# Attention unrolled in couples of units, two heads side by side in the array, and half of a weight product set between the turns

### Which function is being tuned?

```python
# q, k, v: (2, 8, 768, 64); n_global = 8, n_local = 96; all float32
scores = scale * np.matmul(q, k.transpose(0, 1, 3, 2))
scores = np.where(keep, scores - slopes * dist, -1e9)   # keep: first n_global keys, and the last n_local
scores = scores - np.max(scores, axis=-1, keepdims=True)
a = np.exp(scores)
a = a / (np.sum(a, axis=-1, keepdims=True) + 1e-09)
x = np.matmul(a, v)                                     # -> (1536, 512)
for e in range(4):
    h = np.maximum(x @ w1[e], 0.0)
    out += p[:, e:e + 1] * (h @ w2[e])
y = ((out @ m1) * (out @ m2) @ w3) @ w_out
```

### Which lines change?

Scores of the two heads of a unit now lie in rows 0 to 63 and 64 to 127 of the array and go to separate PSUM banks; the product with v gives each head 64 columns of the array. Units go in couples, all 24 couples unrolled; PE's semaphore for scores counts couples. Bias and maximum are one DVE instruction per head (it makes the negated score and its minimum), and DVE adds and inverts the sums of a couple at once. The copy out of PSUM of every odd unit moves from ACT to DVE. Four units instead of three share one output bank. Four of the fold's eight output tiles are made inside the first 16 turns, one step (three matmuls) behind the product and one between the transposes. The bias tables are built between pieces of the fold's low halves.

```diff
+    def later_step(self, pe, m):
+        f, g = self.WIDE + m // KF, m % KF
+        if g == 0:
+            pe.wait_ge(self.mt_lo, f)
+            pe.wait_ge(self.staged, f)
+        last = self.step(f, g, f, g * P)
+        if g == KF - 1:
+            last.then_inc(self.product, 1)
...
+    def bias_of(self, dve, h):
+        nc = self.nc
+        dist, keep = self.tmp[7][:, :], self.tmp[8][:, :]
+        nc.vector.scalar_tensor_tensor(self.bias_w[:, h * WIN:(h + 1) * WIN], dist[:, 0:WIN], -SLOPES[h] / SCALE,
+                                       keep[:, 0:WIN], ALU.mult, ALU.add)
+        nc.vector.scalar_tensor_tensor(self.bias_0[:, h * P:(h + 1) * P], dist[:, WIN:CELLS], -SLOPES[h] / SCALE,
+                                       keep[:, WIN:CELLS], ALU.mult, ALU.add).then_inc(self.bias_ready, 1)
...
-        self.q = [sb(f"q{s}", [D, 2 * S]) for s in range(B)]
-        self.k = [sb(f"k{s}", [D, 2 * KE]) for s in range(B)]
...
+        self.q = [sb(f"q{s}", [P, S]) for s in range(2)]
+        self.k = [sb(f"k{s}", [P, KE]) for s in range(2)]
+        self.v = [sb(f"v{s}", [P, VT * P]) for s in range(2)]
...
+    def scores_of(self, u, h):
+        return self.ps_s[2 * (u // 2 % 2) + h][:, u % 2 * WIN:u % 2 * WIN + self.width(u)]
+
+    def load(self, sp, seg):
+        s, rows = seg % 2, slice(seg * P, (seg + 1) * P)
+        if seg >= 2:
+            sp.wait_ge(self.scored, (seg - 1) * UPP // 2)
+        sp.dma_start(self.q[s][:, :], self.q2[rows, :]).then_inc(self.qk_loaded[s], 16)
+        sp.dma_start(self.k[s][:, :], self.k2[rows, :]).then_inc(self.qk_loaded[s], 16)
+        if seg >= 2:
+            sp.wait_ge(self.attended, (seg - 1) * UPP)
+        sp.dma_start(self.v[s][:, :], self.v2[rows, :]).then_inc(self.v_loaded[s], 16)
...
+    def exponentials(self, act, u):
+        w, r = self.width(u), u % 2 * 2
+        act.wait_ge(self.maxed, u + 1)
         for h in range(2):
-            cols = self.pr[n % NS][:, h * w:(h + 1) * w]
-            last = self.nc.scalar.activation(cols, cols, ACT.Exp, bias=self.nmax[n % NS][:, h:h + 1],
-                                             accum_out=self.den[n % NS][:, h:h + 1])
+            cols = self.pr[u % NS][:, h * w:(h + 1) * w]
+            last = self.nc.scalar.activation(cols, cols, ACT.Exp, bias=self.nmax[u // 2 % 2][:, r + h:r + h + 1],
+                                             scale=-1.0, accum_out=self.den[u // 2 % 2][:, r + h:r + h + 1])
         last.then_inc(self.exped, 1)
...
+    def scalar(self, act, c):
+        nc, u = self.nc, 2 * c + 2
+        if 0 <= u - 1 < UNITS and u % PER_OUT == 0:
+            act.wait_ge(self.attended, u)
+            nc.scalar.activation(self.out_of(self.xh, u // PER_OUT - 1), self.ps_o[:, :],
+                                 ACT.Copy).then_inc(self.x_high, 1)
+        if u + 2 < UNITS:
+            self.exponentials(act, u + 2)
+        if 0 <= u < UNITS:
+            w = 2 * self.width(u)
+            if u >= 2:
+                act.wait_ge(self.attended, u - 1)
             act.wait_ge(self.turned, u + 1)
...
+            nc.scalar.activation(self.pt[0][:, 0:w], self.ps_t[0][:, 0:w], ACT.Copy).then_inc(self.even_copied, 1)
+        if u + 3 < UNITS:
+            self.exponentials(act, u + 3)
...
-            nc.vector.scalar_tensor_tensor(out, self.ps_s[n % NB][:, 0:2 * w], SCALE,
-                                           table[:, bass.ds(it * 2 * w, 2 * w)],
-                                           ALU.mult, ALU.add).then_inc(self.biased, 1)
-            dve.wait_ge(self.biased, u + 1)
-            nc.vector.tensor_reduce(self.nmax[n % NS][:, :], out.rearrange("p (h k) -> p h k", h=2), AX_X, ALU.max,
-                                    negate=True).then_inc(self.maxed, 1)
...
+    def bias_and_max(self, dve, u):
+        w, r, head = self.width(u), u % 2 * 2, u // UPP // 2 * 2
+        table = self.setup.bias_w if u % UPP else self.setup.bias_0
+        dve.wait_ge(self.scored, u // 2 + 1)
+        if u >= NS:
+            dve.wait_ge(self.turned, u - NS + 1)
+        for h in range(2):
+            last = self.nc.vector.tensor_tensor_reduce(
+                self.pr[u % NS][:, h * w:(h + 1) * w], self.scores_of(u, h),
+                table[:, (head + h) * w:(head + h + 1) * w], -SCALE, BIG, ALU.add, ALU.min,
+                self.nmax[u // 2 % 2][:, r + h:r + h + 1])
+        last.then_inc(self.maxed, 1)
...
+        nc, u = self.nc, 2 * c + 2
+        if 0 <= u < UNITS:
+            den = self.den[u // 2 % 2][:, :]
+            dve.wait_ge(self.exped, u + 2)
             nc.vector.tensor_scalar(den, den, 1e-9, None, ALU.add).then_inc(self.summed, 1)
...
+            dve.wait_ge(self.summed, u // 2 + 1)
+            nc.vector.reciprocal(self.rden[u // 2 % 2][:, :], den).then_inc(self.inverted, 1)
+        if 0 <= u - 1 < UNITS and u % PER_OUT == 0:
+            g = u // PER_OUT - 1
+            dve.wait_ge(self.x_high, g + 1)
+            nc.vector.tensor_tensor(self.out_of(self.xl, g), self.ps_o[:, :], self.out_of(self.xh, g).bitcast(F32),
+                                    ALU.subtract).then_inc(self.x_low, 1)
+        for v in (u + 2, u + 3):
+            if v < UNITS:
+                self.bias_and_max(dve, v)
+        if 0 <= u + 1 < UNITS:
+            if u + 1 >= 2:
+                dve.wait_ge(self.attended, u)
+            dve.wait_ge(self.turned, u + 2)
+            nc.vector.tensor_copy(self.pt[1][:, :], self.ps_t[1][:, :]).then_inc(self.odd_copied, 1)
...
+    def scores(self, pe, c):
+        if c >= 2:
+            pe.wait_ge(self.maxed, 2 * c - 2)
+        for u in (2 * c, 2 * c + 1):
+            seg, i = divmod(u, UPP)
+            s = seg % 2
+            key0 = P + (i - 1) * WIN if i else 0
+            if i == 0:
+                pe.wait_ge(self.qk_loaded[s], 32 * (seg // 2 + 1))
+            for h in range(2):
+                head = slice(h * D, (h + 1) * D)
+                last = self.nc.tensor.matmul(self.scores_of(u, h), self.q[s][head, i * P:(i + 1) * P],
+                                             self.k[s][head, key0:key0 + self.width(u)], start=True, stop=True)
         last.then_inc(self.scored, 1)
...
-            for m, (h, c, t) in enumerate(todo):
-                col = (h * len(tiles) + c) * P
-                last = nc.tensor.matmul(out, self.v[s][:, t * VW + D * (h + 1):t * VW + D * (h + 1) + P],
-                                        self.pt[n % 2][:, col:col + P], start=m == 0, stop=m == len(todo) - 1)
...
+        tiles = [QT + i - 1, i] if i else [0]
+        for m, t in enumerate(tiles):
+            for h in range(2):
+                col = (h * len(tiles) + m) * P
+                out = self.ps_o[h * D:(h + 1) * D, u % PER_OUT * P:(u % PER_OUT + 1) * P]
+                last = self.nc.tensor.matmul(out, self.v[s][:, t * P + D * h:t * P + D * (h + 1)],
+                                             self.pt[u % 2][:, col:col + P], start=m == 0, stop=m == len(tiles) - 1)
+        last.then_inc(self.attended, 1)
+
+    def tensor(self, pe, c, between):
+        u = 2 * c + 2
+        if c + 2 < COUPLES:
+            self.scores(pe, c + 2)
+        if 0 <= u - 1 < UNITS:
+            self.attend(pe, u - 1)
+        between(0)
+        if 0 <= u < UNITS:
+            self.turn_over(pe, u)
+            between(1)
+            self.turn_over(pe, u + 1)
+            self.attend(pe, u)
...
+        turns = range(-2, COUPLES)
+        STEPS_A_TURN = 2
+        FOLD_TURNS = KF // STEPS_A_TURN
+        folded_by = fold.STEPS // STEPS_A_TURN
...
+                for c in turns:
+                    if 0 < c <= folded_by and c % FOLD_TURNS == 0:
+                        f = fold.WIDE + c // FOLD_TURNS - 1
+                        fold.store(act, f)
+                        if f + 2 < KF:
+                            fold.high_tile(act, f + 2)
+                    windows.scalar(act, c)
+                    if 0 <= c - folded_by - 1 < EARLY:
+                        dense.weight_high(act, 0, c - folded_by - 1, first=True)
...
-                for n in range(NB):
-                    windows.scores(pe, 0, n)
-                fold.output_tile(pe, KF - 1)
-                windows.tensor(pe, lambda: pe.wait_ge(fold.staged, KF))
+                for c in turns:
+                    def between(m, c=c):
+                        if 0 <= c < folded_by:
+                            fold.later_step(pe, STEPS_A_TURN * c + m)
+
+                    windows.tensor(pe, c, between)
+                pe.wait_ge(windows.x_low, UNITS // PER_OUT)
             with pe.Else():
-                fold.output_tile(pe, KF - 1)
+                for m in range(fold.STEPS):
```

More of the change, by code:

```diff
@@ L43 @@
 NEG = 1.0e9
+BIG = 3.0e38
 UP = 4
@@ L59, in __init__ @@
     def __init__(self, start, end):
-        self.at, self.end, self.low = start, end, start
+        self.at, self.end = start, end
     def __call__(self, nc, name, shape, dt=F32):
@@ L154, in first_loads, with load_tile @@
             wo(s)
```

(198 more changed lines are left out.)

251 lines of the change are left out of this document (48 added, 203 removed).

### What does the profiler show before the change?

One profiled execution on the slowest core, in us unless ns is written; L12 is line 12 of the kernel. 1 busy time (PEld: TensorE's weight loads), 2 busy tenths in 40 slices (PEclk: granted clock), 3 DMA queues, 4 the chain that ended last, 5 costly groups with the idle time before them and its releaser, 6 DMA issues.

```text
span 906.3 us, 14305 instructions
## 1 busy us (share of the span) xinstructions
PE 894.7 (99%) x5062; PEld 852.1 (94%) x5062; DVE 249.8 (28%) x524; ACT 257.6 (28%) x578; POOL 338.9 (37%) x319
## 2 busy tenths in 40 slices
PE   8998999999999999999999999999999999999998
PEld 6877878899999999999999999999999999999897
DVE  4955777412102212211211211221321211111111
ACT  4355777621004201104201114211224421202020
POOL 3433435763118513219513219503319531202020
PEclk9999999999999999999999999999999999999999
DMA  6697644230001300002200002200003200000000
GB/s 210 178 349 171 161 108 104 77 111 0 0 0 49 136 0 0 0 0 93 93 0 0 0 0 95 90 0 0 0 0 107 79 12 23 0 35 0 35 0 35
DMA packets 22948, 53.25 MB, mean 59 GB/s; under 512 B 1920, under 2 KB 14224, under 8 KB 19472
## 3 DMA queue, kind: packets, MB, share of 16 engines
q1 hardware_dynamic: 21712, 50.89, 18.1%
q10 hardware_dynamic: 1152, 2.10, 0.7%
q0 software_dynamic: 64, 0.03, 0.1%
HBM read 47.74 MB, written 5.27 MB: 58 GB/s over the span
## 4 chain that ended last, share of the span: by engine, by line
PE 95%; DMA 3%; DVE 1%; SPq 0%; ACT 0%; issue 0%; POOL 0%
PE bank L51 28%; PE bank L53 28%; PE bank L52 28%; PE bank L617 5%; PE bank L649 4%; PE bank L632 2%; DMA k<-k 2%; DMA fold_mt_raw<-m3t 1%; DVE fold_wo_l L220 0%; ACT fold_mt_h L179 0%; POOL pr L499 0%; SPq L149 0%; SPq L153 0%; DVE pr L564 0%; DVE raw L1084 0%
## 5 line engine op out<-in xcount | busy, mean ns | idle before, releaser
L996 POOL TENSOR_TENSOR hl<-hf,hh 128x384 fp32r<-128x384 f32 x128 | 130.1, 1017 | 296.8 <-ACT hh L938 296.7
L51 PE MATMUL bank<-xh,w1h 128*128 x640 | 213.9, 334 | 0.0
L53 PE MATMUL bank<-xh,w1l 128*128 x640 | 213.8, 334 | 0.0
L52 PE MATMUL bank<-xl,w1h 128*128 x640 | 213.8, 334 | 0.0
L51 PE MATMUL bank<-hh,w2h 128*128 128x384 f32 x512 | 171.0, 334 | 0.0
L52 PE MATMUL bank<-hl,w2h 128*128 128x384 f32 x512 | 171.0, 334 | 0.0
L53 PE MATMUL bank<-hh,w2l 128*128 128x384 f32 x512 | 171.0, 334 | 0.0
L938 ACT ACTIVATE hh<-hf 128x384 fp32r<-128x384 f32 x128 | 67.2, 526 | 322.7 <-DVE hf L1051 322.7
L51 PEld LDWEIGHTS bank<-xh,w1h 128*128 128x128 f32 x640 | 120.1, 188 | 0.3 <-issue 0.2
L52 PEld LDWEIGHTS bank<-xl,w1h 128*128 128x128 f32 x640 | 120.1, 188 | 0.1
L53 PEld LDWEIGHTS bank<-xh,w1l 128*128 128x128 f32 x640 | 120.1, 188 | 0.0
(11 more groups left out here) (95 smaller groups left out, 1048.9 us busy)
## 6 DMA issues: line engine op xcount, KB each, us to landing
raw<-weights SPq DMA_DIRECT2D x20, 1024.0 KB, 4.8
v<-v SPq DMA_DIRECT2D x8, 768.0 KB, 5.6
k<-k SPq DMA_DIRECT2D x8, 704.0 KB, 7.8
fold_mt_raw<-m3t SPq DMA_DIRECT2D x7, 512.0 KB, 3.9
q<-q SPq DMA_DIRECT2D x8, 384.0 KB, 5.1
gate<-gates SPq DMA_DIRECT2D x1, 3072.0 KB, 15.3
out<-raw SPq DMA_DIRECT2D x12, 256.0 KB, 2.0
fold_wo_raw<-m_out SPq DMA_DIRECT2D x8, 256.0 KB, 4.9
```

What stands on the lines that cost most here:

```text
L51: nc.tensor.matmul(out, wh, xh, start=start, stop=False)
L52: nc.tensor.matmul(out, wh, xl, start=False, stop=False)
L53: return nc.tensor.matmul(out, wl, xh, start=False, stop=stop)
L996: nc.gpsimd.tensor_tensor(hl[:, c], hf[f % HF][:, :], hh[:, c].bitcast(F32), ALU.subtract).then_inc(h_low, 1)
```

### How long did it take before?

| what | value |
|---|---|
| time of three runs | 904.15, 905.05, 978.76 us; median 905.05 |
| span of the profiled execution | 906.3 us |
| PE busy over the span | 894.7 us (99%) |
| DVE, ACT, POOL busy over the span | 249.8, 257.6, 338.9 us |
| first scores of attention start | 47.91 us |
| one step of the chain: four records of scores, of transposes, eight records of the product with v | 1.06, 0.59, 0.89 us |
| DVE's add on the sums and reciprocal, each | 0.20, 0.17 us |
| DVE's maximum over 128 x 512 | 0.69 us |
| fold matmul (512 columns), start to start | 0.23 us |

### Did it help?

Change in run time: +2.0%.

The changed kernel takes 924.22 us against 905.89 us for the kernel before, run beside it: a ratio of 1.0203 (95% interval 1.0184 to 1.0221). It is slower, clear of the noise; whether by more than 2% the interval leaves open. One of the four runs of the kernel before, at 978.76 us, was disturbed: 905.89 us is the median with it, 905.05 us without it. The profiled execution spans 922.4 us against 906.3.

A forecast was written before the change was run, and what follows sets the result against it. The prediction took the round through VectorE and ScalarE to bound attention at 5.0 us a turn: 120 us for 24, plus 9, less 4, so 34 + 3 + 125 = 162 us against 171, giving 896 us, range 870 to 922.

The forecast's parts named there:

- The step that failed: Attention's turns: 96 fold matmuls move into them, adding 22 us to TensorE's 66 us for 48 units.
- two heads share the array: Attention on TensorE: 1.06 us of scores and 0.89 us of product halve, about 1.4 us a unit against 2.36.
- the other engines take most of it back: Attention: TensorE alone could end near 125 us; waits among VectorE and ScalarE bring the end to 162 us.
- a round of 4.1 us: Each turn: inversion 0.4, two biases about 0.42 each, exponentials 1.1 twice, even copy 0.6; output copies add 1.8 every second turn.
- the 9 us added for ScalarE's fold tiles and weights: Attention on ScalarE: fold tiles and weights add 9 us to the 120 us of 24 turns; narrow units take 4 off.
- The turns were set to start at 37 us: Start of attention's turns: a start near 34 us plus 3 us, ahead of 125 us of turns.
- The strongest way to the slow side: Attention's turns: no head overlap or lower clock, over 6 us each, end near 187 us; slower by over 2% 0.16.
- the forecast's end of attention at 162 us: End of attention: 34 + 3 + 125 = 162 us against 171 us before, a gain of 9 us.

### Why was the prediction wrong?

The forecast was 896 us, a small gain. The measured time is 924.22 us against 905.89 (ratio 1.0203), a loss, and past the upper bound of 922.

**The main cause of the loss is the order of SyncE's queue, which the forecast never priced.** The load of the gates waits for the fold's last product. Before the change that product came right behind attention's first scores, at 56.7 us; now it comes in the sixteenth of the turns with fold steps, at 124.6 us. The q and k of the seventh segment stand behind the gates' load in SyncE's program, and behind its 3 MB in the DMA queues, so that k landed at 137.7 us: its transfer holds the chain for 12.3 us, and TensorE stood idle for 11.0 of them. With nothing changed but the gates' load behind the other loads, the kernel took 911.1 us: 13.1 of the 18.3 us came back. The step that failed is the one that moved half of the fold into the turns: the forecast charged it as work (22 us of TensorE, 9 us with the weights on ScalarE), and set what waits for its end at nothing, without a reason.

**That two heads share the array was right; the size of one term was off.** It set 1.06 us of scores and 0.89 us of product a unit to half. The changed kernel's chain shows both in one turn; the product of a narrow unit (half the records) stands ahead of them:
```profile
120.51 0.37 PE bank L548 x4
120.88 1.06 PE bank L521 x8
121.94 0.59 PE bank L548 x8
122.53 0.43 PE bank L52
```
Eight records of scores, two units, take the 1.06 us that four did: halved. The product took 0.59 us, not 0.45. The Trainium skill, page TensorEngine Tiling (Array Packing), section Theoretical Speedup, allows up to two times for a dimension of 64: the scores reach it (2.0), the product as a whole doesn't (1.5). Record by record it does. The kernel before has, for a narrow and a whole unit:
```profile
106.17 0.45 PE bank L649 x4
...
108.25 0.89 PE bank L649 x8
```
There four records more cost 0.44 us, here 0.22. What is left of the 0.59 us, 0.15 us, comes once a product whatever its length. It was not in the sum; over 48 products it is 7 us of TensorE's time (an estimate from these rows).

**That the other engines take most of it back was right; that the average fits to the tenth is partly luck.** The forecast was a round of 4.1 us through VectorE's inversion and bias and ScalarE's exponentials and copy, 1.8 us more in every second turn for the output block's two copies, 5.0 us on average. The first 16 turns took 80.3 us, 5.02 each. But the short ones took 4.3 to 4.9 us, not 4.1, and the long ones 5.7 on average, not 5.9; and the 9 us added for ScalarE's fold tiles and weights are not to be seen in these turns, while the last ones ran over. Two runs bear the round out. With the fold steps taken out of the turns, 16 turns took 80.1 us (at a lower clock, 0.89 against 0.98), and the long ones stayed at 5.4 to 6.0 us. With the two copies moved out of the round, and nothing taken off TensorE, the long turns fell to 4.5 to 4.9 us and the kernel from 905.2 to 893.4 us. The chain of the changed kernel over a long turn shows ScalarE's copy in it (xh); VectorE's low half, 0.69 us from 113.39 us, lies between it and the next bias instruction (pr):
```profile
112.13 0.61 PE bank L548 x8
...
112.76 0.61 ACT xh L462
...
114.00 0.28 DVE pr L482
...
114.85 0.57 ACT pr L451 x3
```
The short turns, by contrast, are TensorE's work from end to end on that chain: it was nearly as tight as the round, and without the fold steps most of them fell to 3.9 to 4.1 us. This also answers where the halved work went: it bought back no more than the round left free. The Trainium skill, same page, section PSUM Bottleneck, says that tiling speeds up TensorE and not the emptying of PSUM. The trace agrees: the two copies of a 128 x 512 output block, 0.60 and 0.69 us, and the 0.60 us copy of the transposed attention weights stand in the round that TensorE waits for. The exponentials, which don't empty PSUM, stand in it too.

**The end of attention was set to coincide with the start of the dense stage; it doesn't.** TensorE now waits for the last of the twelve output low halves, and its first dense matmul follows 4.7 us later with no releaser in the profile. Before the change it started 0.5 us ahead of that low half. Let go one low half earlier, the kernel went from 908.1 to 905.2 us, a step inside the intervals of the two times. The traces say more: from the end of the last wait that held TensorE to its first dense matmul it took 4.1 to 4.7 us in the changed kernel and in every variant of it, whichever wait was the last. In the kernel before it was 1.3 us (ScalarE's last copy ended at 170.31 us, the matmul started at 171.62), filled by the last product. The forecast had put the gap at nothing. Why it is longer in the unrolled kernel stays open; that it is the fetch of instructions behind a jump is only argued. The Trainium skill, page Runtime: NRT & Kernel Launch, section Instruction fetch mechanics, says that a taken branch out of the two pages at hand makes the sequencer fetch its target before it goes on. One packet of each of two instruction queues moves between 181 and 186 us, which fits and does not prove it; which engine fetched them is not shown.

**Smaller terms.** The turns were set to start at 37 us and their first reciprocal comes at 41.1. The first half of the fold ended 3.2 us later than before, at a time when the bias tables stand between the fold's low halves on VectorE; TensorE waited 4.4 us for those low halves, against 3.3 before. No run takes the tables' share apart. The last turns were put at 5.0 us and took up to 7.0: GpSimd made a 1.27 us weight half ahead of each division. With each half made a turn later, behind a division, the last four turns took 2.8 us less (and the kernel 908.1 against 911.1 us).

**The strongest way to the slow side, 921 us, came near the measured time by another road.** It held that the heads don't overlap, which was false, or that the granted clock falls in the last eight turns, which was true: 0.70 to 0.77, and 0.86 and 0.73 without the wait for k. It priced this at 25 us. What the traces show of its cost is 1.8 us at the start of the dense stage and 1.6 us on the chain in the last turns (two products of eight records at 1.05 us instead of 0.59, and the last sixteen at 1.91 instead of twice 0.59; an estimate from these pieces alone). From 139.5 us to the end of the last product the other engines hold more of the chain than TensorE does. No run holds the clock and changes nothing else, so its full cost stays open.

Together, on the forecast's end of attention at 162 us (the end of the last low half): 12.3 us for k, 4.1 us for the start and 2.8 us for the turns themselves (140.1 us from the first reciprocal to the end of attention, less 12.3, against 125) give the measured 181.2 us; then come 4.7 us of gap instead of none, and 1.8 us of dense matmuls at the lower clock.

### What carries over to other kernels?

Work that is spread thin over a later stage takes everything with it that waits for its end. List those waiters, and look what else stands behind them in an in-order queue, transfers above all. When an engine's work in a pipelined loop is halved, write down the round of waits through the other engines before counting the gain; here moving two copies out of that round, and nothing else, brought 905.2 us to 893.4. And a releaser named by a profile is worth a look at the code: here it named an engine whose part had long been done.

### What did the hardware show that was not expected?

A matmul of the fold that follows products with 64-column weights holds the chain 0.43 us, the same one behind transposes 0.23 us (changed kernel, chain):
```profile
108.22 0.43 PE bank L52
...
109.12 0.44 PE bank L531 x4
109.55 0.23 PE bank L52
```
So it cost 0.20 us to go from weights of 64 columns to weights of 128. Into the product it cost the 0.15 us told above. The transposes show the same in both kernels: two and four records take 0.37 and 0.59 us behind scores, which use 64 rows (kernel before), and 0.22 and 0.44 us behind fold matmuls, which use the whole array as they do (changed kernel): 0.15 us more, once a group. The kernel before paid this too. The Trainium skill, page TensorEngine Tiling (Array Packing), section Key Properties, says that a change of the tiling mode drains the engine; the trace agrees, with 0.15 to 0.20 us each.

Ahead of attention, VectorE's bias instructions of 384 columns took 0.3 to 0.6 us alone and 2.76 us when one began beside GpSimd's 2.40 us subtraction (changed kernel, timeline):
```profile
16.51 2.40 POOL L203 TENSOR_TENSOR fold_mt_l<-fold_mt_raw,fold_mt_h 128x1024 fp32r<-128x1024 f32 x1 [2.51 <-ACT fold_mt_h L160]
16.56 2.76 DVE L375 SCALAR_TENSOR_TENSOR bias_tmp<-bias_tmp,bias_tmp 128x384 f32<-128x384 f32 x1
```
It shows again at 22.54 us: a bias instruction of 128 columns, 0.27 to 0.28 us alone, took 2.50 us beside GpSimd's next subtraction. In the turns, where VectorE reads one operand from PSUM, it kept its 0.42 us beside GpSimd's divisions. That the operand in PSUM makes the difference is not shown.
